# Value matmuls of three query tiles in one row, and other places for marks and turned outputs

## The edit

All matmuls of one group of three query tiles against the values are now issued in one row (six matmuls), in slots 1, 3, 7 and 9 of a pair, and ScalarE copies their result in the same slots. The first marks (OHA) move from m1 of slots 2 and 8 to m2 of slots 1 and 7; the second marks (OHB) from m2 to m1 of slots 2 and 8. The first turned output moves from m1 of slots 4 and 10 to m2 of slots 2 and 8, the second from m2 to m1 of slots 4 and 10.

```diff
--- before.py
+++ after.py
@@ -375,16 +375,16 @@
                 return None if first else (TURN, n, 1, -1)
 
             return ((this_head(T1B), this_head(CL)),
+                    (None, this_head(OHA)),
+                    (this_head(OHB), turn_last(0)),
                     (None, None),
-                    (this_head(OHA), this_head(OHB)),
-                    (None, None),
-                    (turn_last(0), turn_last(1)),
+                    (turn_last(1), None),
                     (next_head(T1A), None),
                     (next_head(T1B), next_head(CL)),
+                    (None, next_head(OHA)),
+                    (next_head(OHB), turn(0)),
                     (None, None),
-                    (next_head(OHA), next_head(OHB)),
-                    (None, None),
-                    (turn(0), turn(1)),
+                    (turn(1), None),
                     (head_after(T1A), None))[i]
 
         def uses_in(slots, first, last):
@@ -412,6 +412,8 @@
         END = PROLOGUE + FIRST_USES + USES * (PAIRS - 2) + uses_in(SLOTS, False, True)
         LAST_TURN = tuple((1, 2 * PAIRS - 1, TURN, n, END + n) for n in range(2))
 
+        OUTPUTS_AT = {1: -1, HT: 0, QT + 1: 1, QT + HT: 2}
+
         def pair_at(u):
 
             return u // (H // 2), u % (H // 2)
@@ -437,7 +439,7 @@
 
         def marked_at(u, h):
 
-            return around(u, QT * (1 - h) + 2)[1][0][-1]
+            return around(u, QT * (1 - h) + 2)[0][0][-1]
 
 
         def xp_bank(half):
@@ -744,14 +746,6 @@
                                    k_lh[h][:, at], start=False, stop=True)
                 mm.then_inc(s_scores, 1)
 
-            def outputs(h, g, part):
-
-                for kt in range(2 * part, 2 * part + 2):
-                    half = kt % 2
-                    mm = pe.matmul(pv_bank[half * D:(half + 1) * D, 0:HALF], v_rows[h][:, kt, :],
-                                   probsT[:, g % 2, kt, :], start=(part == 0), stop=(part == 2))
-                return mm
-
             misc_use(FIRST_HEAD)
             head_ready(0, OHB)
             scores(0)
@@ -761,7 +755,6 @@
 
             def pair(u):
                 for i in range(SLOTS):
-                    g = i // HT
                     m1, m2 = around(u, i)
 
                     pe.wait_ge(s_probs, SLOTS * u + i + 1)
@@ -781,27 +774,26 @@
                             mm = pe.transpose(pt_bank[:, bank, kt * P:(kt + 1) * P],
                                               probs[:, i % 2, (bank * HT + kt) * P:(bank * HT + kt + 1) * P], ident)
                         mm.then_inc(s_ptp, 1)
-                    if g >= 1:
-                        half_outputs(u, g - 1, i % HT)
-                    elif not isinstance(u, int) or u:
-                        half_outputs(u - 1, 3, i % HT)
+                    if i in OUTPUTS_AT and (OUTPUTS_AT[i] >= 0 or not isinstance(u, int) or u):
+                        group = OUTPUTS_AT[i]
+                        half_outputs(*((u, group) if group >= 0 else (u - 1, 3)))
                     misc_use(m2)
 
-            def half_outputs(u, g, part):
-                if part == 0:
-
-                    pe.wait_ge(s_pta, SLOTS * u + HT * (g + 1) + 1)
-                    pe.wait_ge(s_ptd, SLOTS * u + HT * (g + 1) + 1)
-                    pe.wait_ge(s_vsp, 2 * u + g // 2 + 1)
-
-                    pe.wait_ge(s_outT, 4 * u + g + 1)
-                mm = outputs(g // 2, g, part)
-                if part == 2:
-                    mm.then_inc(s_pv, 1)
+            def half_outputs(u, g):
+
+                pe.wait_ge(s_pta, SLOTS * u + HT * (g + 1) + 1)
+                pe.wait_ge(s_ptd, SLOTS * u + HT * (g + 1) + 1)
+                pe.wait_ge(s_vsp, 2 * u + g // 2 + 1)
+
+                pe.wait_ge(s_outT, 4 * u + g + 1)
+                for kt in range(QT):
+                    half = kt % 2
+                    mm = pe.matmul(pv_bank[half * D:(half + 1) * D, 0:HALF], v_rows[g // 2][:, kt, :],
+                                   probsT[:, g % 2, kt, :], start=(kt < 2), stop=(kt >= QT - 2))
+                mm.then_inc(s_pv, 1)
 
             loop_pairs(pe, pair)
-            for part in range(3):
-                half_outputs(PAIRS - 1, 3, part)
+            half_outputs(PAIRS - 1, 3)
             misc_use(LAST_TURN)
 
 
@@ -1061,11 +1053,9 @@
                             q_high(to, 2 * u + 2 - to, turned_at(u, to))
                         else:
                             k_high(to, 2 * u + 2 - to)
-                    if i % HT == HT - 1:
-                        if i >= HT:
-                            copy_outputs(u, i // HT - 1)
-                        elif not isinstance(u, int) or u:
-                            copy_outputs(u - 1, 3)
+                    if i in OUTPUTS_AT and (OUTPUTS_AT[i] >= 0 or not isinstance(u, int) or u):
+                        group = OUTPUTS_AT[i]
+                        copy_outputs(*((u, group) if group >= 0 else (u - 1, 3)))
 
             loop_pairs(act, pair)
             copy_outputs(PAIRS - 1, 3)
```

## The computation

```python
# q, k, v: (2, 8, 768, 64); centroids: (8, 16, 64)
q_assign = argmax(q_n . c_n)           # nearest centroid of each query, by cosine
k_assign = argmax(k_n . c_n)
mask = q_assign[..., :, None] == k_assign[..., None, :]
scores = where(mask, q @ k.T / sqrt(D), -1e9)
attn = softmax(scores)
x = (attn @ v) as (1536, 512)          # heads side by side
...                                    # top-2 mixture of 8 experts, then a three-way max FFN
```

## Where the time went without the edit

| What | Before |
|---|---|
| median of 3 runs | 958.42 us (957.99 to 959.09) |
| profiled execution: its time, its span | 959.51 us, 957.7 us |
| TensorE, VectorE, ScalarE busy over the span | 890.5, 585.6, 484.9 us |
| TensorE, VectorE, ScalarE busy from 138 to 174 us (36 us of attention) | 35.15, 28.06, 25.56 us |
| granted TensorE clock in that stretch | 1.00 |
| TensorE, one set of scores, start to the next work's start (139.99 to 140.80) | 0.81 us |
| TensorE, one set of marks, start to the next work's start (140.80 to 141.13) | 0.33 us |

### Its profile

The page is one execution under the profiler, slowest core; times in us unless marked ns, Lnnn a source line. Parts: engine busy times, 40 slices in busy tenths (PEclk is TensorE's granted clock), DMA queues, the critical chain, the costliest instruction groups (busy, mean ns, idle before and its releaser), DMA issues.

```text
span 957.7 us, 17295 instructions
## 1 busy us (share of the span) xinstructions
PE 890.5 (93%) x5783; PEld 755.6 (79%) x5783; DVE 585.6 (61%) x929; ACT 484.9 (51%) x842; POOL 149.7 (16%) x162
## 2 busy tenths in 40 slices
PE   5999999999999429999999999999996999999998
PEld 4767766776776229998989989898884999999997
DVE  4777677777777567767667676586767423323322
ACT  4776777677676226756547464574646111111111
POOL 2222222222221011111011110111104011011000
PEclk9999999999999759999999999999998999999999
DMA  5112112112100067968878678796784021021000
GB/s 114 26 42 52 41 25 66 41 25 49 34 25 17 17 232 245 374 218 261 272 236 302 216 254 279 236 298 208 246 321 145 24 66 44 22 66 49 17 23 23
DMA packets 119661, 125.62 MB, mean 131 GB/s; under 512 B 45520, under 2 KB 90704, under 8 KB 119632
## 3 DMA queue, kind: packets, MB, share of 16 engines
q1 hardware_dynamic: 112944, 102.69, 34.2%
q0 software_dynamic: 6688, 22.55, 7.2%
HBM read 110.80 MB, written 14.42 MB: 131 GB/s over the span
## 4 chain that ended last, share of the span: by engine, by line
PE 77%; DVE 12%; issue 5%; ACT 3%; DMA 1%; DVEq 0%; SPq 0%; POOL 0%; ACTq 0%; POOLq 0%
PE ps L834 18%; PE ps L836 18%; PE ps L835 18%; PE ps L751 6%; PE ps L781 4%; PE ps L741 3%; PE ps L706 3%; PE ps L717 2%; PE ps L743 2%; DVE negmax L1314 2%; PE ps L703 1%; DVE q_hl L1257 1%; DVE w_lo L1462 1%; PE ps L827 1%; DVE ffn_w_lo L1481 1%
## 5 line engine op out<-in xcount | busy, mean ns | idle before, releaser
L1462 DVE TENSOR_TENSOR w_lo<-raw,w_hi 128x1024 fp32r<-128x1024 f32 x152 | 182.2, 1223 | 72.6 <-ACT w_hi L1092 72.3
L1092 ACT CAST w_hi<-raw 128x1024 fp32r<-128x1024 f32 x152 | 155.5, 1052 | 49.8 <-PE ps L836 49.8
L834 PE MATMUL ps<-xT_hi,ffn_w_hi 128*128 128x256 f32 x432 | 123.4, 286 | 5.2 <-DVEq L1595 3.5
L835 PE MATMUL ps<-xT_lo,ffn_w_hi 128*128 128x256 f32 x432 | 122.9, 284 | 0.0
L836 PE MATMUL ps<-xT_hi,ffn_w_lo 128*128 128x256 f32 x432 | 122.8, 284 | 0.0
L834 PE MATMUL ps<-xT_hi,w_hi 128*128 128x256 f32 x384 | 109.8, 286 | 2.4 <-DVE xT_lo L1470 1.9
L1314 DVE TENSOR_REDUCE negmax<-ps 128x1 f32<-128x768 f32 x96 | 91.6, 954 | 31.9 <-PE ps L743 31.4
L836 PE MATMUL ps<-xT_hi,w_lo 128*128 128x256 f32 x384 | 109.6, 285 | 0.0
L835 PE MATMUL ps<-xT_lo,w_hi 128*128 128x256 f32 x384 | 109.6, 285 | 0.0
L834 PE MATMUL ps<-w_hi,hT_hi 128*128 128x512 f32 x248 | 98.2, 396 | 1.9 <-DVE hT_lo L1518 1.9
L836 PE MATMUL ps<-w_hi,hT_lo 128*128 128x512 f32 x248 | 96.7, 390 | 0.0
(11 more groups left out here) (196 smaller groups left out, 1647.7 us busy)
## 6 DMA issues: line engine op xcount, KB each, us to landing
raw<-in_moe_w SPq DMA_DIRECT2D x152, 512.0 KB, 4.6
expert_out<-y_sb POOLq DMA_DIRECT2D x12, 512.0 KB, 3.5
f_raw<-in_ffn_w SPq DMA_DIRECT2D x3, 1536.0 KB, 13.5
qk<-in_q SPq DMA_DIRECT2D x16, 192.0 KB, 2.8
qk<-in_k SPq DMA_DIRECT2D x16, 192.0 KB, 3.3
vals<-in_v SPq DMA_DIRECT2D x16, 192.0 KB, 3.3
x<-x_pair SPq DMA_DIRECT2D x8, 384.0 KB, 3.0
out<-y_sb SPq DMA_DIRECT2D x6, 512.0 KB, 2.8
```

Of the source, the lines that this page charges most:

```text
L834: pe.matmul(dst, a_hi, b_hi, start=first, stop=False)
L835: pe.matmul(dst, a_hi, b_lo, start=False, stop=False)
L1092: act.copy(w_part(0, c), raw[:, c, :]).then_inc(s_split_a, 1)
L1462: dve.tensor_tensor(w_part(1, c), raw[:, c, :], w_part(0, c).bitcast(F32), ALU.subtract).then_inc(s_split_d, 1)
```

## On the chip

Change in run time: +5.4%.

| What | Before | After |
|---|---|---|
| median | 958.83 us (957.99 to 960.83, 5 runs) | 1011.92 us (1006.54 to 1013.78, 5 runs) |
| ratio of after to before | | 1.0541 (95% interval 1.0511 to 1.0572) |
| span of the profiled execution | 957.7 us | 1004.7 us |
| mean granted TensorE clock over the span | 0.975 | 0.946 |
| TensorE, VectorE, ScalarE busy, 138 to 174 us | 35.15, 28.06, 25.56 us | 33.04, 21.38, 21.47 us |

The change makes the kernel 5.4% slower. All of the profile's 47 us lie in the attention stage, which ends near 320 us before and near 368 us after. The profiled execution is the shortest of the five after the change (1006.54 us); the other four took 1011.26 to 1013.78 us at a mean clock of 0.941.

The account below looks back on a forecast made before the run. The prediction took TensorE as the limit in the attention stage, busy 35.15 of each 36 us. It summed 958.4 + 32 (idling) - 14 (visits) - 3 (old waits) to about 974 us, range 961 to 987 us.

Parts of the forecast that it names:

- the wait that it named: Attention stage, before the first turned output: TensorE idles about 2.3 us for the bank in 14 heads, 32 us.
- ScalarE's chain: Slots 1 and 7: mark copies, high part of k, output's copy, exponential, second marks' copies take 4.1 us until the bank is free.
- The second marks: TensorE's work during ScalarE's copies: second marks counted at 0.33 us, within 1.8 us with scores and transposes of probabilities.
- the gathered value matmuls: Attention stage: four of six visits per head go away, 0.15 to 0.30 us saved each, about 14 us for 64.
- the old wait for the copied output: Attention stage: TensorE's waits for the copied output go away, saving 3 us.
- The step that failed: Summing for the whole kernel: 32 us of idling added to 958.4 us, 14 and 3 us taken off, about 974 us.
- The other side: ScalarE reaches second marks early, bank free in time, only savings count: near 941 us; chance of over 0.2% faster 0.13.

## Looking back

### Why the prediction was wrong in size, though right in direction and in the wait that it named

The main cause of the measured loss: fourteen times TensorE stands still for about 2.4 us before the first turned output (TURN), because ScalarE, working in order, must first do the copies of the first marks (OHA), the high part of k, the output's copy, an exponential and the copies of the second marks (OHB) before the one shared PSUM bank is free; and after eleven of these waits TensorE works at its lower clock, for the next 5.92 us (granted clock 0.50 or 0.51, seven heads) or for a part of them (0.71, four heads). The first is 33.6 us of waits in the trace; the second was removed alone by filling the waits with idle transposes, which brought the kernel from 1011.9 to 980.7 us with the clock at 1.00. Putting ScalarE's high part of k and output copy ahead of the marks cut the wait to 1.1 us and kept the clock at 1.00: 961.5 us.

- That TensorE would idle between the first marks and the first turned output, about 2.3 us in each of 14 heads or 32 us, was right in its cause and about 7 us too small. The trace has 14 waits of about 2.4 us before the first turned output, 33.6 us, and 15 of about 0.36 us before the second marks, 5.4 us: 39 us, or 2.8 us a head. ScalarE's chain was read from durations before the change, 4.1 us; it took 4.35 us, with the read of the exponential's sums (0.19 us) that the sum had left out, and TensorE started 0.30 us after its end.
- The second marks were counted as work that TensorE has at once; but they too need the bank, which ScalarE frees 0.36 us after the scores in between are done. So a part of the same idle time falls before them.
- That the gathered value matmuls would save about 14 us, and the old wait for the copied output another 3 us, was about right: a head without its waits went from 18.60 to 17.52 us, or some 17 us in 16 heads, and the old waits, 3.1 us in 13, went away. With these figures the sum is 958 + 39 - 20, or 977 us (the prediction's own terms make 973.4 us, which it gave as about 974); with its waits filled by transposes the kernel takes 980.7 us.
- The step that failed: the sum charged each wait its own length (the 32 us) and let the work behind it run at its old speed. In eleven heads it did not. At a granted clock of 0.51 the next turned output took 1.57 us and not 0.89 us, and the time from first to second turned output grew from 5.13 us to between 6.72 and 8.35 us, 26.9 us in sum. This term stood nowhere in the prediction. It brings 977 us to about 1004 us, where the profiled execution took 1006.5 us; the other four took 1011 to 1014 us at a lower mean clock (0.941 against 0.946), and no trace shows how many of their heads were slow. The profile before gave a hint: from 320 to 360 us, where TensorE is busy for only 10.03 us, its clock is 0.54. The Trainium skill ("TensorE: Matmul & The Clock Gate", section "HAM oscillation — how this bites in real kernels") describes a kernel in which a wait for data in each turn of a loop, longer than the waits here, makes the next turn's matmuls start at the low clock; eleven of fourteen heads here agree, three do not.
- The other side, in which ScalarE reaches the marks in time and the kernel ends near 941 us, did not come about, and would not have come about from the rows alone: with the marks and turned outputs at their old places the kernel took 957.2 us, because the rows also remove the work that stood between first and second use of the bank (waits of 0.7 and 0.3 us a head). The moves without the rows took 987.5 us. Neither half explains the loss by addition (-1 and +29 us against +53 us): together they make the wait of 2.4 us that was followed by the low clock in eleven of fourteen heads. The moves alone left waits of 1.9 us, and there the clock held in the profiled execution, while one run of four took 998.78 us at a mean clock of 0.961.

### What to carry to other kernels

When work is gathered on the engine that sets the pace, write down for the engine that serves it the list of its instructions between two uses of a shared buffer, in its program order, and compare it with what the pacing engine has to do meanwhile; ready work placed behind a wait counts as unready. Put on the serving engine whatever does not depend on that wait ahead of it: two moved calls were worth 50 us here, with not an instruction less. And if TensorE is the pacing engine, price a new repeated wait of a few microseconds not only at its length: look at the granted clock behind it, and fill a short loop of such waits with spare transposes to separate the two costs.

### What the runs showed of the hardware that was not expected

The clock did not answer to a wait's length alone. In the changed kernel twelve waits of 2.42 to 2.47 us were followed by a granted clock of 0.50 or 0.51 after 91, 114, 160, 183, 248, 271 and 317 us, by a mixture in three heads (after 138, 206 and 295 us; 1.25 to 1.32 us for six records of the turned output), and by 1.00 after 71 and 228 us. Of two waits of 2.19 us one was followed by 1.00 (after 51 us) and one by a mixture (after 339 us, 1.33 us). In the profiled executions with waits of 1.9 us (the moves alone) and 1.1 us (ScalarE's new order) it stayed at 1.00 through these heads; that waits of 1.9 us are never followed by a lower clock is not shown, since one of four runs of the moves alone had a mean clock of 0.961 against 0.976 to 0.977. What decides between equal waits is left open.

Twenty transposes whose result nobody reads, 2.26 us of TensorE time a head, made the kernel with the change 31.2 us faster.
